# First key tile loaded and last store issued from ScalarE's queue, last token tile copied by two engines

## The chip, the core and the metric

The kernel runs on one core of a Trainium2 chip. A core has five engines that run side by side: TensorE (PE in the profile, its weight loads PEld) multiplies matrices into the eight banks of PSUM, VectorE (DVE) and ScalarE (ACT) read those banks and write SBUF, GpSimd (POOL) works from SBUF to SBUF, and SyncE (SP) issues DMAs. A semaphore lets an instruction of one engine wait for one of another. SyncE and ScalarE can each issue DMAs to a queue of their own; the packets of both are moved by the core's 16 DMA engines. The metric is the time of one execution on the device, in microseconds (us), smaller is better.

## The reference, cut to what matters

```python
# q, k, v: 2 x 8 heads x 768 tokens x 64
keep   = (pos_k < 4) | (0 <= pos_q - pos_k < 128)      # 4 sink tokens and a window of 128
a      = softmax(where(keep, q @ k.T / 8, -1e9))
x      = (a @ v)  as 2 x 768 x 512
# mixer 1 (rank 32, 2048 hidden channels)
u      = x + (x.T @ U @ V).T
x      = u + relu(u @ w_ch1) @ w_ch2
# mixer 2 (256 token channels, 1536 hidden channels)
u      = x + (relu(x.T @ w_tok1) @ w_tok2).T
out    = u + relu(u @ w_ch1) @ w_ch2                    # 2 x 768 x 512, fp32
```

## The kernel before

All five engines walk through one list of steps, `plan`, and each issues its own part of every step in the order of that list. No scheduler moves anything: the order of the code is the order on each engine, and semaphores do the rest. The tokens of a batch are six tiles of 128 (`NQ` = 6, `P` = 128), so there are twelve (`NTILES`), and tile T of q, k or v is a 128 x 512 fp32 block of 256 KB, gathered from eight heads in runs of 64 numbers (256 bytes).

The plan begins with `("qT", 0), ("kT", 0), ("qsplit", 0), ("ksplit", 0)` and then `("qT", 1)`. For "qT" and "kT", TensorE turns a tile of q or k in four 128 x 128 pieces by products with the identity (L1408). Around them it runs products of the identity with itself whose result nobody reads (`keep_busy`, L1393: eight before tile 0 of q, six before tile 1, two before the first scores). ScalarE and VectorE then split the turned keys into a high and a low part (`k_hi` at L946 and L947 by ScalarE, `k_lo` at L565 by VectorE), and TensorE forms the scores of the first head from them (L1431). From there each head needs scores, the masked maximum (VectorE, L1156), the exponential (ScalarE, L908), a turn of the probabilities (L1441) and the product with the values (L1461).

SyncE issues every DMA. Its program begins with the loads of tile 0 of q (L675) and of k (L677), tile 0 of v (L683), tile 1 of q and k, and then a wait for GpSimd before eight small loads of the sink values (L717). ScalarE's first instruction of work is the table load ahead of L946, once the keys of tile 0 have been turned.

The plan ends with the second half of batch 1 in mixer 2. Its three token tiles (i = 0, 1, 2) are summed up in three PSUM banks by the matmuls of L1635, and the last chunk's nine matmuls finish tile 0, then 1, then 2. VectorE copies each finished bank to `o_stage` (L1332), the very last one in two halves of 256 columns (L1332 and L1334), and SyncE stores each: L737 for two whole tiles and the first half of the last, L743 for its second half. `store` waits for `m_drained` or `last_drained`, which VectorE's copies raise; at the very end SyncE waits for `out_stored` and `last_stored`, which the stores raise when they have landed.

Of the kernel before, what the change touches and what calls it, by code (L numbers as in the profile page):

```python
# [5 lines left out]
def attention_then_two_mixers(  # L6
# [307 lines left out]
    with ExitStack() as ctx:  # L314
# [347 lines left out]
        T_RAW = {T1: 0, T2: 1, T3: 2, T4: 3}  # L662
        T_SUMMED = {T1: 2, T2: 6, T3: 5, T4: 7}

        block = ctx.enter_context(nc.Block())

        @block.sync
        def _(sp):
            def heads(x, T):
                return x[T // NQ, :, T % NQ * P:(T % NQ + 1) * P, :].rearrange("h p d -> p h d")  # L670

            def load_qk(T):
                if T >= 2:
                    sp.wait_ge(tp_ready, tp_at["kT", T - 2] + 1)
                sp.dma_start(q_nat[:, T % 2, :].rearrange("p (h d) -> p h d", h=H), heads(q, T)) \  # L675
                  .then_inc(q_loaded[T % 2], 16)
                sp.dma_start(k_nat[:, T % 2, :].rearrange("p (h d) -> p h d", h=H), heads(k, T)) \  # L677
                  .then_inc(k_loaded[T % 2], 16)

            def load_v(T):  # L680
                if T >= 3:
# [47 lines left out]
            def store():  # L729
                nonlocal stored  # L730
                use, b, t = stores.pop(0)
                cols = slice(0, DM // 2 if stored == NTILES - 1 else DM)
                if copied_by_act(use[0]):
                    sp.wait_ge(y_copied, use[1] + 1)
                else:
                    sp.wait_ge(m_drained, drained_at[use] + 1)
                sp.dma_start(out[b, t * P:(t + 1) * P, cols], o_stage[:, stored % 3, cols]) \  # L737
                  .then_inc(out_stored[stored % 3], 16)
                stored += 1
                if stored == NTILES:  # L740
                    cols = slice(DM // 2, DM)
                    sp.wait_ge(last_drained, 1)
                    sp.dma_start(out[b, t * P:(t + 1) * P, cols], o_stage[:, (stored - 1) % 3, cols]) \  # L743
                      .then_inc(last_stored, 16)

            for s in plan:
                if s[0] == "kT" and s[1] + 2 < NTILES:
# [145 lines left out]

        @block.scalar
        def _(act):
            def high_of(key, rows, dst, func):
                act.wait_ge(m_ready, m_at[key] + 1)
                nc.scalar.activation(dst, m_tile(key)[0:rows, 0:dst.shape[-1]], func).then_inc(hi_ready, 1)
# [14 lines left out]
            for s in plan:  # L913
# [111 lines left out]
                elif s[0] == "tsplit":  # L1025
                    _, layer, b, n = s
                    part = (T1, T2, T3, T4)[n]
                    act.wait_ge(t_summed, 7 * SEVEN.index((layer, b)) + T_SUMMED[part])
                    nc.scalar.activation(b_hi[:, part], t_raw[:, T_RAW[part]], ACT.Copy).then_inc(t_high, 1)
                elif s[0] == "wsplit":  # L1030
                    at = s[1]
                    raw, hi = w1_raw[:, at % 2], a_hi[at % 2]
                    act.wait_ge(w1_loaded[at % 2], 16 * (at // 2 + 1))
                    if at >= 2:
                        act.wait_ge(p_ready, 7 * (at - 1))
                    nc.scalar.activation(hi[:, A11:A12 + 1].rearrange("p a k f -> p (a k) f"), raw[:, :, 0:P],
                                         ACT.Copy).then_inc(w1_high, 1)
                    act.wait_ge(w1_summed, 4 * at + 2)
                    nc.scalar.activation(hi[:, S3:A22 + 1].rearrange("p a k f -> p (a k) f"), raw[:, :, P:2 * P],
                                         ACT.Copy).then_inc(w1_high, 1)  # L1040
                    act.wait_ge(w1_summed, 4 * (at + 1))
                    nc.scalar.activation(hi[:, S1:S4 + 1].rearrange("p a k f -> p (a k f)"),
                                         w1_sums[:, :, :, :].rearrange("p a k f -> p (a k f)"),
                                         ACT.Copy).then_inc(w1_high, 1)
                elif copied_by_act(s) and ends(s):
                    for i in range(TPH):
                        act.wait_ge(m_ready, m_at[s[:4], i] + 1)
                        act.wait_ge(out_stored[i], 16)
                        nc.scalar.activation(o_stage[:, i, :], m_tile((s[:4], i))[:, :], ACT.Copy).then_inc(y_copied, 1)
                elif s[0] == "s1":  # L1050
                    at = pair_at[s[1:]]
                    act.wait_ge(p_ready, 7 * at + 1)
                    if at:
                        act.wait_ge(c12_low, at)
                    nc.scalar.activation(first_copy, banks[Z_BANKS[s[1:3]][0]][:, 0:HALF], ACT.Copy) \
                      .then_inc(p1_copied, 1)
                elif s[0] == "s2":
                    _, layer, b, g = s
                    at = pair_at[s[1:]]
                    act.wait_ge(c22_ready, at + 1)  # L1060
                    nc.scalar.activation(y_part(2 * g + 1, 0), c22_sum, ACT.Relu).then_inc(c22_high, 1)
                    act.wait_ge(p_ready, 7 * at + 5)
                    nc.scalar.activation(hid_hi[:, 2 * g % 4, :], banks[Z_BANKS[s[1:3]][0]][:, 0:HALF], ACT.Relu) \
                      .then_inc(c11_high, 1)
                    act.wait_ge(c21_ready, at + 1)
                    nc.scalar.activation(hid_hi[:, (2 * g + 1) % 4, :], c21_sum, ACT.Relu).then_inc(c21_high, 1)
                    act.wait_ge(c12_ready, at + 1)
                    nc.scalar.activation(y_part(2 * g, 0), c12_sum, ACT.Relu).then_inc(c12_high, 1)

        @block.vector  # L1070
        def _(dve):
# [15 lines left out]
            for s in plan:  # L1087
# [229 lines left out]
                elif s[0] == "mm2" and ends(s):  # L1317
                    _, layer, b, half, f = s
                    for i in range(TPH):
# [3 lines left out]
                        if layer == 1:  # L1323
                            nc.vector.tensor_tensor(x_nat[:, b, t, :], y, x_nat[:, b, t, :], ALU.add) \
                              .then_inc(x2_added, 1)
                        else:
                            if stored == 0:
                                dve.wait_ge(V_split, 2)
                            if stored >= 3:
                                dve.wait_ge(out_stored[stored % 3], 16 * (stored // 3))  # L1330
                            cols = slice(0, DM // 2 if s == plan[-1] and i == TPH - 1 else DM)
                            nc.vector.tensor_copy(o_stage[:, stored % 3, cols], y[:, cols]).then_inc(m_drained, 1)  # L1332
                            if cols.stop < DM:
                                nc.vector.tensor_copy(o_stage[:, stored % 3, cols.stop:], y[:, cols.stop:]) \  # L1334
                                  .then_inc(last_drained, 1)
                            stored += 1

        @block.tensor
# [326 lines left out]
```

## Time and profile before

| | |
|---|---|
| median of 3 runs | 627.77 us (627.64 to 627.9) |
| the profiled execution's own time | 627.96 us |
| its span, first to last instruction | 626.0 us |
| granted TensorE clock, mean over the span | 1.00 of full speed |
| TensorE busy | 614.5 us, 98% of the span |
| first slice of 40 (15.65 us), TensorE busy | 7 tenths |
| DMA engines, first slice | 8 tenths busy, 170 GB/s |
| bytes moved | 65.59 MB, 105 GB/s over the span |

The profile cuts the span into 40 slices and gives the busy share of each engine in tenths. TensorE has 9 in nearly all of them, 7 in the first and in the last. The change touches only those two ends, so they are read from the timeline, the chain of waits that ended last, and tables of short windows. The execution's own time is 1.96 us above its span, and 0.19 us above the median.

### The profile page before, as it was taken

To read this page: it belongs to the slowest core of one execution; us is meant where nothing else is said; L and a number is where in the kernel's file an instruction comes from. 1 tells how busy PE (TensorE), PEld (TensorE's weight loads), DVE (VectorE), ACT (ScalarE), POOL (GpSimd) and SP (SyncE) were. 2 spreads that over 40 slices of the span, in tenths; PEclk is the share of its full clock that TensorE was granted. 3 is DMA by queue.
4 is the path that set the end of the run, shared out by engine and by line. 5 is a ranking of instruction groups with operands and counts; after the bars stand their busy time and mean duration, and the time that the engine had idled before them with its cause. 6 is when DMAs were issued, how large, how long until landed. Compare 5 with 4: busy or idle time off the path is not lost.

```text
span 626.0 us, 10351 instructions
## 1 busy us (share of the span) xinstructions
PE 614.5 (98%) x3462; PEld 555.0 (89%) x3462; DVE 352.4 (56%) x756; ACT 324.3 (52%) x726; POOL 401.9 (64%) x425
## 2 busy tenths in 40 slices
PE   7999899999999999999999999999999999999997
PEld 6898799999999989999999888899998888999986
DVE  6777654564455636867567721585666227665411
ACT  4667665555545555645445444544453437454321
POOL 7776467988978685665756655567566537666352
PEclk9999999999999999999999999999999999999999
DMA  8482534453234425423232332422323433421142
GB/s 170 97 184 52 118 85 122 116 135 104 83 102 148 113 81 148 102 81 91 83 115 87 107 103 87 122 87 70 115 85 118 129 108 84 152 85 37 49 161 74
DMA packets 88467, 65.59 MB, mean 105 GB/s; under 512 B 43040, under 2 KB 72480, under 8 KB 88416
## 3 DMA queue, kind: packets, MB, share of 16 engines
q1 hardware_dynamic: 88416, 64.95, 37.1%
q8 instruction: 28, 0.46, 0.3%
q14 instruction: 23, 0.19, 0.1%
HBM read 61.52 MB, written 3.15 MB: 103 GB/s over the span
## 4 chain that ended last, share of the span: by engine, by line
PE 89%; DVE 3%; ACT 3%; issue 2%; POOL 2%; DMA 1%; DVEq 0%; ACTq 0%; SPq 0%
PE bank L1635 34%; PE bank L1385 23%; PE bank L1600 10%; PE bank L1461 5%; PE bank L1431 4%; PE bank L1564 3%; PE bank L1514 3%; PE bank L1441 2%; PE bank L1540 1%; PE bank L1408 1%; POOL w_lo L889 1%; PE bank L1627 1%; PE bank L1495 1%; ACT probs L908 1%; DMA k_nat<-in_k_dram 1%
## 5 line engine op out<-in xcount | busy, mean ns | idle before, releaser
L889 POOL TENSOR_TENSOR w_lo<-w_raw,w_hi 128x512 fp32r<-128x512 f32 (+1 forms) x158 | 210.4, 1339 | 137.9 <-ACT w_hi L922 136.9
L922 ACT ACTIVATE w_hi<-w_raw 128x512 fp32r<-128x512 f32 (+1 forms) x158 | 96.6, 618 | 53.9 <-PE bank L1635 36.9
L1635 PE MATMUL bank<-w_hi,hid_hi 128*128 128x512 f32 x216 | 86.4, 400 | 0.0
L1635 PE MATMUL bank<-w_hi,hid_lo 128*128 128x512 f32 x216 | 85.0, 394 | 0.0
L1635 PE MATMUL bank<-w_lo,hid_hi 128*128 128x512 f32 x216 | 84.8, 392 | 0.0
L908 ACT ACTIVATE probs<-masked,neg_max 128x264 f32<-128x264 f32 x96 | 49.5, 516 | 62.2 <-DVE neg_max L1156 61.6
L1635 PE MATMUL bank<-w_hi,y_hid 128*128 128x512 f32 x216 | 71.1, 394 | 0.2
L1156 DVE CUSTOM_DVE_ANT_0 masked<-bank,masks 128x264 f32<-128x264 f32 x96 | 41.1, 428 | 28.1 <-PE bank L1431 25.2
L1461 PE MATMUL bank<-v_nat,probs_T 128*128 128x64 f32 x352 | 50.2, 261 | 0.4 <-ACT probs_T L970 0.4
L1461 PEld LDWEIGHTS bank<-v_nat,probs_T 128*128 128x128 f32 x352 | 47.9, 190 | 1.8 <-ACT probs_T L970 1.1
L1635 PEld LDWEIGHTS bank<-w_hi,y_hid 128*128 128x128 f32 x216 | 40.6, 188 | 9.5 <-POOL w_lo L889 1.5
L1635 PEld LDWEIGHTS bank<-w_hi,hid_lo 128*128 128x128 f32 x216 | 40.5, 188 | 8.9
L1385 PE MATMUL bank<-b_hi,a_hi_even 128*128 128x384 f32 x140 | 47.2, 337 | 0.1
L1385 PE MATMUL bank<-b_hi,a_lo_even 128*128 128x384 f32 x140 | 47.0, 336 | 0.0
L1385 PE MATMUL bank<-b_hi,a_lo_odd 128*128 128x384 f32 x140 | 47.0, 336 | 0.0
L1385 PE MATMUL bank<-b_hi,a_hi_odd 128*128 128x384 f32 x140 | 47.0, 336 | 0.0
L1385 PE MATMUL bank<-b_lo,a_hi_odd 128*128 128x384 f32 x140 | 46.9, 335 | 0.0
L1385 PE MATMUL bank<-b_lo,a_hi_even 128*128 128x384 f32 x140 | 46.9, 335 | 0.0
L1635 PEld LDWEIGHTS bank<-w_lo,hid_hi 128*128 128x128 f32 x216 | 40.6, 188 | 6.8
L1635 PEld LDWEIGHTS bank<-w_hi,hid_hi 128*128 128x128 f32 x216 | 40.8, 189 | 6.6
L1600 PE MATMUL bank<-uT_hi,w_hi 128*128 128x384 f32 x128 | 45.3, 354 | 0.7 <-DVE uT_lo L1083 0.5
L1600 PE MATMUL bank<-uT_lo,w_hi 128*128 128x384 f32 x128 | 43.2, 338 | 0.0
(178 smaller groups left out, 1496.7 us busy)
## 6 DMA issues: line engine op xcount, KB each, us to landing
w_raw<-in_moe_w_ch_dram SPq DMA_DIRECT2D x144, 256.0 KB, 2.7
w_raw<-in_moe_w_ch_dram SPq DMA_DIRECT2D x20, 512.0 KB, 3.5
q_nat<-in_q_dram SPq DMA_DIRECT2D x12, 256.0 KB, 3.2
k_nat<-in_k_dram SPq DMA_DIRECT2D x12, 256.0 KB, 4.0
v_nat<-in_v_dram SPq DMA_DIRECT2D x12, 256.0 KB, 4.2
out_dram<-o_stage SPq DMA_DIRECT2D x11, 256.0 KB, 3.4
w_raw<-in_moe_w_tok_dram SPq DMA_DIRECT2D x6, 256.0 KB, 2.6
w_raw<-in_moe_w_tok_dram SPq DMA_DIRECT2D x8, 192.0 KB, 2.3
```

The costliest lines, as they stand in the source:

```text
L889: nc.gpsimd.tensor_tensor(w_lo[:, split % NW, 0:n], w_raw[:, split % NR, 0:n], w_hi[:, split % NW, 0:n].bitcast(f32), ALU.subtract) \
L908: nc.scalar.activation(probs[:, u % 4, :], masked[:, u % 3, :], ACT.Exp, bias=neg_max[:, u % (2 * H):u % (2 * H) + 1], scale=-1.0, accum_o ...
L922: nc.scalar.activation(w_hi[:, split % NW, 0:n], w_raw[:, split % NR, 0:n], ACT.Copy) \
L1156: nc.vector.tensor_tensor_reduce(out=masked[:, u % 3, :], in0=s_slots(u)[0][:, 0:NK], in1=masks[:, mask_of(T), :], scale=1.0, scalar=3.0e3 ...
L1385: last = mm(bank[:, 0:HALF], w[at % 2][:, a, k, :], u[:, b_part, k, :], start=(first and n == 0), stop=(n == 5), skip_group_check=True)
L1431: last = mm(bank[:, 0:NK], queries, keys(ks, T, h // 2, h % 2), start=(n == 0), stop=(n == len(passes) - 1))
L1441: last = nc.tensor.transpose(tp_banks[tp_bank_of[s]][:, j * P:(j + 1) * P], probs[:, u % 4, col:col + P], ident[:, :])
L1461: last = mm(o_bank(T)[:, h * D:(h + 1) * D], probs_T[:, u % 2, j * P:(j + 1) * P], v_nat[:, tile % 3, h * D:(h + 1) * D], start=(h == 0 an ...
L1514: last = mm(m_tile(use)[:, :], w[:, slot, cols], x[:, t % 2, :], start=(t == 0 and n == 0), stop=(t == NQ - 1 and n == 2), skip_group_chec ...
L1564: last = mm(m_tile((s[:4], d))[:, 0:HALF], tok[:, g, rows], w[:, slot, 0:HALF], start=False, stop=(g == KG - 1 and n == 2), skip_group_che ...
L1600: last = mm(m_tile(use)[:, 0:HALF], w[:, slot, rows], u[:, kk, cols], start=(n == 0), stop=(n == 3 * KD - 1))
L1635: last = mm(m_tile(use)[:, :], stationary, w[:, slot, :], start=False, stop=(final and n == 2), skip_group_check=True)
```

## The change

Three edits at the two ends of the program:

1. The load of tile 0 of k moves from SyncE's program to the head of ScalarE's. SyncE goes on from tile 0 of q straight to tile 0 of v.
2. The last token tile is split by partitions and no longer by columns: VectorE copies partitions 0 to 63 (all 512 columns), ScalarE partitions 64 to 127, each from the same PSUM bank.
3. SyncE stores the first 64 rows and ScalarE's queue the other 64, after a wait on `last_drained`, which ScalarE's own copy raises.

```diff
 def load_qk(T):
     ...
-    sp.dma_start(k_nat[:, T % 2, :].rearrange("p (h d) -> p h d", h=H), heads(k, T)) \
-      .then_inc(k_loaded[T % 2], 16)
+    if T:
+        sp.dma_start(k_nat[:, T % 2, :].rearrange("p (h d) -> p h d", h=H), heads(k, T)) \
+          .then_inc(k_loaded[T % 2], 16)
...
 def store():
     ...
-    cols = slice(0, DM // 2 if stored == NTILES - 1 else DM)
+    rows = P // 2 if stored == NTILES - 1 else P
     ...
-    sp.dma_start(out[b, t * P:(t + 1) * P, cols], o_stage[:, stored % 3, cols]) \
+    sp.dma_start(out[b, t * P:t * P + rows, :], o_stage[0:rows, stored % 3, :]) \
       .then_inc(out_stored[stored % 3], 16)
     stored += 1
-    if stored == NTILES:
-        cols = slice(DM // 2, DM)
-        sp.wait_ge(last_drained, 1)
-        sp.dma_start(out[b, t * P:(t + 1) * P, cols], o_stage[:, (stored - 1) % 3, cols]) \
-          .then_inc(last_stored, 16)
...
 @block.scalar
 def _(act):
+    nc.scalar.dma_start(k_nat[:, 0, :].rearrange("p (h d) -> p h d", h=H), heads(k, 0)) \
+      .then_inc(k_loaded[0], 16)
...
+    elif s == plan[-1]:
+        n, rows, key = NTILES - 1, slice(P // 2, P), (s[:4], TPH - 1)
+        act.wait_ge(m_ready, m_at[key] + 1)
+        act.wait_ge(out_stored[n % 3], 16 * (n // 3))
+        nc.scalar.activation(o_stage[rows, n % 3, :], m_tile(key)[rows, :], ACT.Copy) \
+          .then_inc(last_drained, 1)
+        act.wait_ge(last_drained, 1)
+        t = NQ * P - P // 2
+        nc.scalar.dma_start(out[s[2], t:t + P // 2, :], o_stage[rows, n % 3, :]).then_inc(last_stored, 16)
...
-    cols = slice(0, DM // 2 if s == plan[-1] and i == TPH - 1 else DM)
-    nc.vector.tensor_copy(o_stage[:, stored % 3, cols], y[:, cols]).then_inc(m_drained, 1)
-    if cols.stop < DM:
-        nc.vector.tensor_copy(o_stage[:, stored % 3, cols.stop:], y[:, cols.stop:]) \
-          .then_inc(last_drained, 1)
+    rows = slice(0, P // 2 if s == plan[-1] and i == TPH - 1 else P)
+    nc.vector.tensor_copy(o_stage[rows, stored % 3, :], y[rows, :]).then_inc(m_drained, 1)
```

SyncE's program at its start, before (L675 loads q, L677 k, L683 v, L717 the sinks):

```order
L667 UNCONDITIONAL_BRANCH [waits barrier_Pool_Activation_PE_DVE_SP_release]
L675 DMA q_nat<-in_q_dram 128x8x64
L677 DMA k_nat<-in_k_dram 128x8x64
L683 DMA v_nat<-in_v_dram 128x8x64
L675 DMA q_nat<-in_q_dram 128x8x64
L677 DMA k_nat<-in_k_dram 128x8x64
L717 DMA o_stage<-in_v_dram 4x2x64 [waits vsink_zeroed]
```

The same place after the change:

```order
L670 UNCONDITIONAL_BRANCH [waits barrier_Pool_Activation_PE_DVE_SP_release]
L675 DMA q_nat<-in_q_dram 128x8x64
L684 DMA v_nat<-in_v_dram 128x8x64
L675 DMA q_nat<-in_q_dram 128x8x64
L678 DMA k_nat<-in_k_dram 128x8x64
L718 DMA o_stage<-in_v_dram 4x2x64 [waits vsink_zeroed]
```

Tile 0 of k has left the queue, and v and the second q and k stand one place further ahead. ScalarE's program at its start, after the change:

```order
L890 UNCONDITIONAL_BRANCH [waits barrier_Pool_Activation_PE_DVE_SP_release]
L892 DMA k_nat<-in_k_dram 128x8x64
L945 ACT_TABLE_LOAD [waits tp_ready]
L945 ACTIVATE k_hi<-bank 64x4x3x4 [waits khi_zeroed]
L946 ACTIVATE k_hi<-bank 64x4x128
```

The load stands first; the table load keeps its place behind the wait for the turned keys (`tp_ready`). SyncE's program at its end, before:

```order
L710 DMA w_raw<-in_moe_w_ch_dram 128x512 [waits wlo_ready]
L737 DMA out_dram<-o_stage 128x512 [waits m_drained] x2
L737 DMA out_dram<-o_stage 128x256 [waits m_drained]
L743 DMA out_dram<-o_stage 128x256 [waits last_drained]
L314 UNCONDITIONAL_BRANCH [waits out_stored2,last_stored,out_stored1,out_stored0]
```

And ScalarE's program at its end, after the change (L921 rounds weight chunks, with nothing behind its last one before):

```order
L921 ACTIVATE w_hi<-w_raw 128x512 [waits chunk_done,w_loaded0]
L921 ACTIVATE w_hi<-w_raw 128x512 [waits chunk_done,w_loaded1]
L1048 ACTIVATE o_stage<-bank 64x512 [waits out_stored2,m_ready]
L1052 DMA out_dram<-o_stage 64x512 [waits last_drained]
L314 UNCONDITIONAL_BRANCH
```

The second half of the last store has left SyncE for ScalarE, with the copy ahead of it.

## Rows read from the trace of the kernel before

**Rows 1.** From the page: the chain that ended last, shares of the span by engine.
```profile
PE 89%; DVE 3%; ACT 3%; issue 2%; POOL 2%; DMA 1%; DVEq 0%; ACTq 0%; SPq 0%
```

**Rows 2.** The chain in order of time, 0 to 14 us: start us, us, what.
```profile
1.31 4.04 DMA k_nat<-in_k_dram
...
5.39 1.13 PE bank L1408 x4
...
6.60 1.28 ACT L946
...
8.69 0.80 DVE k_lo L565 x2
```

**Rows 3.** Timeline, SyncE's queue at the start: start us, us, instruction.
```profile
0.81 0.44 SPq L675 DMA_DIRECT2D q_nat<-in_q_dram  x1
1.31 0.57 SPq L677 DMA_DIRECT2D k_nat<-in_k_dram  x1
```

**Rows 4.** Timeline, 0 to 12 us, VectorE and TensorE; the releaser stands in brackets.
```profile
1.32 1.82 DVE L1073 MEMSET k_hi<- 128x2112 f32 x1 [1.32 <-PEq L1654]
...
4.19 1.11 PE L1408 MATMUL bank<-ident,q_nat 128*128 128x128 f32 x4 [0.63 <-DMA q_nat<-in_q_dram]
...
6.30 1.49 PE L1393 MATMUL bank<-ident 128*128 128x128 f32 x6
...
7.80 1.11 PE L1408 MATMUL bank<-ident,q_nat 128*128 128x128 f32 x4
...
10.86 0.60 PE L1408 MATMUL bank<-ident,k_nat 128*128 128x128 f32 x4
```

**Rows 5.** Windows, three of five from 2.0 to 4.5 us; the last column is GB/s.
```profile
2.00:2.50 0.50, 0.50 (x4) 0.50 (x3) 0.50 (x1) 0.00 (x0) 0.50 (x1) 1.00 0.50 116
2.50:3.00 0.50, 0.50 (x4) 0.50 (x4) 0.50 (x1) 0.00 (x0) 0.50 (x1) 1.00 1.06 242
...
4.00:4.50 0.50, 0.31 (x2) 0.31 (x3) 0.24 (x1) 0.00 (x0) 0.50 (x2) 1.00 1.29 234
```

**Rows 6.** Timeline of the end: VectorE's last copies, three of SyncE's last four stores.
```profile
622.03 0.33 SPq L737 DMA_DIRECT2D out_dram<-o_stage  x1
...
621.99 1.10 DVE L1332 COPY o_stage<-bank 128x512 f32<-128x512 f32 x2
623.01 0.41 DVE L1334 COPY o_stage<-bank 128x256 f32<-128x256 f32 x1
...
623.12 0.42 SPq L737 DMA_DIRECT2D out_dram<-o_stage  x1
623.59 0.46 SPq L743 DMA_DIRECT2D out_dram<-o_stage  x1
```

**Rows 7.** Windows of the end, four of ten from 622.75 us on; GB/s last.
```profile
622.75:623.00 0.25, 0.00 (x0) 0.00 (x0) 0.25 (x1) 0.00 (x0) 0.00 (x0) 1.00 0.49 188
...
624.00:624.25 0.25, 0.00 (x0) 0.00 (x0) 0.00 (x0) 0.00 (x0) 0.00 (x0) 1.00 0.98 373
...
624.50:624.75 0.25, 0.00 (x0) 0.00 (x0) 0.00 (x0) 0.00 (x0) 0.00 (x0) 1.00 1.06 344
...
625.00:625.25 0.25, 0.00 (x0) 0.00 (x0) 0.00 (x0) 0.00 (x0) 0.00 (x0) 1.00 0.23 70
```

**Rows 8.** By line: min/median/max ns of one; for stores, issue to landing in us.
```profile
L1332 DVE COPY o_stage<-bank x9: 424/691/692, 480.3 to 622.7; 128x512 f32<-128x512 f32 x8, 128x256 f32<-128x256 f32 x1
...
L947 ACT ACTIVATE k_hi<-bank x2: 579/580/580, 8.0 to 8.7; 64x512 fp32r<-64x512 f32 x2
...
DMA to landing us min/median/max: 1.9/1.9/1.9
```

**Rows 9.** Timeline, 12.5 to 21 us: a head's pace on TensorE, and VectorE's longest step.
```profile
13.27 0.33 PE L1461 MATMUL bank<-v_nat,probs_T 128*128 128x64 f32 x2
...
13.92 0.36 PE L1461 MATMUL bank<-v_nat,probs_T 128*128 128x64 f32 x2
...
17.04 1.62 DVE L1095 TENSOR_TENSOR v_sink<-o_stage,v_sink 32x512 fp32r<-32x512 f32 x1
```

More of the change, by code:

```diff
@@ L663, in attention_then_two_mixers, with heads @@
         T_SUMMED = {T1: 2, T2: 6, T3: 5, T4: 7}
+        def heads(x, T):
+            return x[T // NQ, :, T % NQ * P:(T % NQ + 1) * P, :].rearrange("h p d -> p h d")
         block = ctx.enter_context(nc.Block())
@@ L668, in _ @@
         def _(sp):
-            def heads(x, T):
-                return x[T // NQ, :, T % NQ * P:(T % NQ + 1) * P, :].rearrange("h p d -> p h d")
             def load_qk(T):
```

## The prediction, made before the changed kernel ran

> **What bounds the kernel now.** First the page: TensorE carries 89% of the chain that ended last, DMA only 1% of it [rows 1]. So nearly all of the 626.0 us of span is matmul time that this change doesn't touch. What is left is short: the stretch before TensorE is fed, and the stretch after its last matmul. I read these from the chain of waits in order of time, then the timeline of the first 12 us and of the last 5 us, and for the DMA engines the tables of short windows.
>
> At the start the chain is: the load of tile 0 of k, issued at 1.31 and used at 5.39; its turn on TensorE, 1.13 us; the table load on ScalarE, 1.28 us from 6.60; the split of the keys on ScalarE and VectorE (four instructions in two pairs, the first from 8.69 to 9.49), which releases the first scores [rows 2]; and from there mostly TensorE. A delay of the turned keys moves everything behind it, and a gain does too, as long as something else isn't late next. At the end the chain leaves TensorE at about 622.65, where the last copy can begin (two copies end at 623.09, the second is 0.42 long [rows 6]), goes through VectorE's copy and the stores, and closes when the last store has landed: issued at 623.59 [rows 6], landed 1.9 us later [rows 8], which is 625.5 of 626.0.
>
> **The loads at the start.** What is removed is one place in SyncE's queue: v moves up into k's place, and k is issued by ScalarE, not at 1.31 but as soon as ScalarE runs. When that is, no row of ScalarE tells; SyncE's first instruction starts at 0.81 [rows 3] and VectorE's first, which waits for nothing either, at 1.32 [rows 4]. So k is issued between 0.5 us earlier and at the same time.
>
> The issue isn't what the load waits for, though. Adding up the windows from 2.0 us on (116, 242, 269, 275, 234 GB/s for 0.5 us each, the first two and the last of them in rows 5), the DMA engines have moved the 262 KB of q at about 3.3 us and the 524 KB of q and k at about 4.3 us. TensorE starts on q at 4.19 [rows 4] and on k at 5.39 [rows 2]. So each tile is used some 0.9 to 1.1 us after its last byte, and k's 4.04 us from issue to use are mostly the queue of bytes: q's first, then its own. With k on a second queue the bytes are no fewer; only their order can change. Three orders are possible, and the trace of before, where one queue carries everything, shows none of them apart:
> - Shared: both queues feed the engines in turn. Both tiles are complete when 524 KB have moved, if they start together. That is at 4.3 us as before, or about 0.3 us earlier if the slow first window (116 GB/s, against 242 in the next) is filled by k: 0.5 us times about 130 GB/s is 65 KB, at 270 GB/s 0.25 us. If k starts 0.5 us late, v takes the other share once q is done; q is then complete after 58 + 2 x 204 = 466 KB, at about 4.05, and k after 58 + 524 = 582 KB, at about 4.55. With 0.9 to 1.1 us on top, TensorE gets q at 4.9 to 5.4, and k at 5.0 to 5.6.
> - In order of issue: as before, 4.19 and 5.39.
> - Better than before: q is not held up at all, and k comes much sooner.
>
> Now TensorE. It turns q first, by the plan, then k. A turn of four takes 0.91 us from its start to the next instruction's start at this point: k starts at 5.39 and the group behind it at 6.30 [rows 2, 4]. In the shared order k is therefore no earlier than 0.91 us after q: 5.8 to 6.2, or when it has landed itself, which is sooner. I take q at 5.05, about the middle of the two shared cases, and so k at 5.96 in place of 5.39: **+0.57 us**. The cover that is lost here is the 0.5 us in which k's bytes came in beside q's turn. The table load can't hide any of it, since it stands behind the wait for the turned keys, on the same engine. Bounds: below, q at 4.19 and k right behind its turn, at 5.10, is -0.29 us; above, q at 5.4 is +0.9 us. The middle case is nearest to the rows in one respect: the engines are full (share 1.06 to 1.29) from 2.5 us on [rows 5], so who shares them gives time to the other.
>
> The other steps there: the DMA instruction costs ScalarE about 0.44 to 0.57 us [rows 3], hidden because ScalarE has no work before 6.6 us. SyncE reaches the sink loads 0.6 us earlier (k's 0.57 [rows 3]) but waits there for GpSimd as before, so what lies behind doesn't move. VectorE's work on q (two instructions on 128 x 512, 0.69 us each as in rows 8) ends with q at 5.05 at about 7.6, before the keys are split: hidden. Tile 1 of q starts its turn at 7.80, and the whole row of five tiles is as long in bytes as before, so it lands as before; with k's turn from 5.96, the six idle products behind it and that turn end by about 9.6, and the first scores move from 9.5 to 10.1 anyway: hidden.
>
> The Trainium skill speaks against this edit. Its page "DMA: Bandwidth & Descriptors", section "Queues, rings and completion order", says that each DMA engine takes turns between the queues that it has work for, packet by packet; and its section "Issuing engines are not separate DMA queues" says that issuing from several engines saves only the time of issuing. By the first the shared order holds, and by both k gains nothing from a queue of its own. The trace of before can't confirm either, since no second queue is in it.
>
> **The end.** Before, the last tile is copied in two halves of 256 columns (0.42 and 0.41 us) and stored by issues at 623.12 and 623.59; the second one waited for SyncE, busy until 623.54 (623.12 + 0.42), not for its copy, done at 623.42 [rows 6]. After, VectorE's half has 64 partitions but all 512 columns, and such a copy goes by columns: 0.69 us for 512 [rows 8]. It starts at 622.67 and ends at 623.36. ScalarE's takes 0.58 us for 64 x 512 from PSUM [rows 8] and ends at 623.25 or so. Both stores are issued at 623.3 to 623.4, on two engines: about **0.2 us** earlier than 623.59. The semaphore wait of ScalarE on its own copy delays nobody, since nothing is queued behind its store. That the two engines read one bank at once has a row: ScalarE's second `k_hi` row, from 8.7, runs beside VectorE's from 8.69 in the same bank and takes 580 ns as the first did [rows 2, 8].
>
> But the first half isn't stored at 623.12 any more, and the DMA engines are full here. From 622.87 to about 625.06 they move 786 KB without a pause, at 360 to 385 GB/s for the two whole tiles and 324 to 344 for the last one with its runs of 1 KB [rows 7]. The last bytes move 1.47 us after the last issue, while the first ones of a store need about 0.84 (622.03 to 622.87) [rows 6, 7]: the last half stands in a queue. After the change the two whole tiles are through at 624.26; the last tile's stores, issued at 623.39, are ready at 624.23, just in time; its 262 KB in runs of 2 KB take 0.69 us at 380 GB/s and end at 624.95, **0.11 us** earlier than now. Bounds: if the issue alone counted, -0.2 us; if the second queue has a slower start, or reading 64 partitions at a time costs the engines as much as runs of 1 KB do, up to +0.2 us. I take -0.11, since the full windows are what the rows show.
>
> The same page of the Trainium skill says, under "Rules for kernel authors", that two transfers to disjoint halves of the partitions aren't worth it, because they share the same DMA engines. By that rule this edit would bring nothing by itself. The estimate above credits it only with the longer runs; without them the sum would be 0.1 us higher.
>
> **The sum.** +0.57 - 0.11 = +0.46 us. On the profiled execution, 627.96, that is 628.4, with a span of 626.5; it is 0.19 above the median of the runs, so for the median 627.77 + 0.46 = **628.2**.
>
> **Between the ends** the same instructions run in the same order, but they meet in another phase. One example of what that is worth: VectorE's step on the sink values at 17.04 takes 1.62 us [rows 9] where other copies of 512 columns take 0.69 [rows 8], and it is in the chain. A shift by half a microsecond can cost or give back some 0.5 us here. This goes into the range, not into the sum.
>
> **The rivals.**
> - Order of issue (25%): the second queue's bytes come behind q's as before, or v's extra share makes up for the earlier issue. Front 0, end -0.11: 627.7. For it: both queues might be filled through one place, and the first window, at half rate, looks like filling rather than moving.
> - k truly sooner (15%): q unharmed, k at 5.10, and the end at its best: -0.29 - 0.2 = -0.5 us, 627.3. For it: the half empty first window, which a second queue might fill. Against it: full engines from 2.5 us on. More than this isn't to be had at the start, since TensorE needs 0.91 us for q first.
> - Slower by a clock step (8%): all turns before 9.2 us go at the pace of 1.2 GHz (0.91 us for four), the same turn at 10.86 takes 0.60 us in all [rows 4]: the engine has gone to 2.4 GHz in between. Before it had a pause of 0.63 us ahead of q's turn. With q at 5.05 the pause is 1.5 us, and the rise could come later, with the heads' work begun at half pace. A head takes 0.65 us of TensorE there (13.27 to 13.92) [rows 9]; each one at half pace costs another 0.65. It decides from two heads on; with three it is 0.46 + 1.95 = +2.4, so 630.2. Against it: the granted clock reads 1.00 in all these windows, so the profile doesn't place the rise.
> - The shared case itself has 52%.
>
> **How the numbers follow.** The likeliest case gives 628.2; its own range, with the bounds of both ends and the phase, is 627.6 to 629.0. With the order of issue and most of the gain case the range is 627.1 to 629.1. A measurement can tell about 0.2%, 1.26 us, from no change. No case but the clock step reaches that on the slow side, together with a bad phase on the shared one: 10%. On the fast side it would take twice the best sum: 4%. The rest, 86%, is no change.
>
> **What would show it.** In the profile after: ScalarE's DMA at 0.8 to 1.3 us; TensorE's first turn of q at 4.9 to 5.3 with a wait on its load, k's 0.91 us behind it; the first pair of L565 ending at 10.1 in place of 9.49. If q still starts at 4.19, the shared order is wrong. At the end: two stores issued within 0.1 us of each other, 0.7 us after the last matmul, and all bytes through 2.3 us after that matmul. What would make the sum wrong: a second queue that changes the total rate of small packets, or a phase effect of over 0.5 us in the attention's first heads.

## The result, and the profile after

| | before | after |
|---|---|---|
| median of 20 runs each | 627.78 us (627.33 to 628.95) | 628.78 us (628.38 to 629.76) |
| ratio after / before | | 1.0016, 95% interval 1.001 to 1.0022 |
| span of the profiled execution | 626.0 us | 626.8 us |
| last matmul to end of span | 3.36 us | 3.93 us |

The changed kernel is 0.16% slower: 1.00 us by the medians, where +0.46 was forecast. It lies within the stated range (627.1 to 629.1) and within 0.2% of before. One thing has to be known to read all medians here: the executions of most of these kernels fall in two groups, the second some 0.8 to 0.9 us above the first, and a median jumps when the share of the second group changes. One profiled execution of the second kind is shown below; the profiles put it down to the moment at which TensorE goes to its higher pace.

The start, in the timeline of after, 0 to 12 us. These rows stand against [rows 3, 4]:

```profile
0.81 0.45 SPq L675 DMA_DIRECT2D q_nat<-in_q_dram  x1
0.81 0.48 ACTq L892 DMA_DIRECT2D k_nat<-in_k_dram  x1
...
4.79 1.11 PE L1413 MATMUL bank<-ident,q_nat 128*128 128x128 f32 x4 [1.23 <-DMA q_nat<-in_q_dram]
...
5.70 1.06 PE L1413 MATMUL bank<-ident,k_nat 128*128 128x128 f32 x4
...
6.84 1.28 ACT L945 ACT_TABLE_LOAD   x1 [6.84 <-PE bank L1413]
```

ScalarE issues k's load at 0.81, half a microsecond earlier than SyncE did. q is used at 4.79 in place of 4.19, and k's turn starts 0.91 us behind it, at 5.70 in place of 5.39. The turn is over at 6.77 and not at 6.52, and the table load starts 0.24 us later (6.84 for 6.60 [rows 2]). All that follows is 0.24 us later as well: TensorE's last matmul ends at 622.87, against 622.64.

Why q is late is told by the packets of each queue. From the view of the DMA queues of after, up to 3.0, 3.5, 4.0 and 4.5 us (q1 is SyncE's queue, q10 ScalarE's; the columns are packets, MB, share):

```profile
q1 hardware_dynamic: 607, 0.16, 44.7%
q10 hardware_dynamic: 67, 0.02, 5.0%
...
q1 hardware_dynamic: 889, 0.23, 49.3%
q10 hardware_dynamic: 318, 0.08, 17.9%
...
q1 hardware_dynamic: 1049, 0.26, 46.3%
q10 hardware_dynamic: 734, 0.19, 33.0%
...
q1 hardware_dynamic: 1271, 0.32, 48.4%
q10 hardware_dynamic: 1030, 0.26, 39.6%
```

A tile is 1024 packets of 256 bytes. Up to 3.0 us the second queue has moved 67, although its load was issued in the same instant as q's, whose queue had 607. From 3.0 us on it moves 251, 416 and 296 packets in each half microsecond while the first moves 282, 160 and 222. So q pays for k: its last 400 packets took until about 3.9 us, where they were through at 3.3 before. And k is through only at 4.5, no earlier than in SyncE's queue. The other kernels bear this out. In the six profiled executions with a load on the second queue q is used at 4.55 to 5.14, in the eight without one at 4.10 to 4.35.

The end, in the timeline of after from 622 us, to be read against [rows 6]:

```profile
622.90 0.59 ACT L1048 ACTIVATE o_stage<-bank 64x512 f32<-64x512 f32 x1 [7.47 <-PE bank L1640]
...
623.53 0.57 ACTq L1052 DMA_DIRECT2D out_dram<-o_stage  x1
...
623.62 0.54 SPq L738 DMA_DIRECT2D out_dram<-o_stage  x1
```

and the windows of after (GB/s last), to be read against [rows 7], with the two halves' time from issue to landing:

```profile
624.25:624.50 0.25, 0.00 (x0) 0.00 (x0) 0.00 (x0) 0.00 (x0) 0.00 (x0) 1.00 0.92 344
624.50:624.75 0.25, 0.00 (x0) 0.00 (x0) 0.00 (x0) 0.00 (x0) 0.00 (x0) 1.00 0.09 25
624.75:625.00 0.25, 0.00 (x0) 0.00 (x0) 0.00 (x0) 0.00 (x0) 0.00 (x0) 1.00 1.01 238
625.00:625.25 0.25, 0.00 (x0) 0.00 (x0) 0.00 (x0) 0.00 (x0) 0.00 (x0) 1.00 0.83 156
625.25:625.50 0.25, 0.00 (x0) 0.00 (x0) 0.00 (x0) 0.00 (x0) 0.00 (x0) 1.00 0.98 262
625.50:625.75 0.25, 0.00 (x0) 0.00 (x0) 0.00 (x0) 0.00 (x0) 0.00 (x0) 1.00 0.96 369
...
out_dram<-o_stage ACTq DMA_DIRECT2D x1, 128.0 KB, 2.4
out_dram<-o_stage SPq DMA_DIRECT2D x1, 128.0 KB, 2.6
```

Both copies and both issues came as forecast, 0.66 and 0.75 us after the last matmul. Their bytes did not. After the two whole tiles the engines stand still for a quarter of a microsecond, and then the last 262 KB take from 624.75 to about 625.8 us, the first 0.7 us of it at 156 to 262 GB/s, where the last tile of before moved at 324 to 344 without a pause [rows 7]. The halves come one after the other: the view of the DMA queues has ScalarE's (q10) up to about 625.4 and SyncE's (q1) behind it. Packets, MB and share of the engines' time, from 624.7 to 625.0, 625.0 to 625.3, and 625.4 to 625.6 us:

```profile
q10 hardware_dynamic: 29, 0.06, 84.4%
...
q10 hardware_dynamic: 28, 0.06, 99.8%
...
q1 hardware_dynamic: 34, 0.07, 89.2%
```

Shared out over 16 engines, a 2 KB packet of ScalarE's half keeps its engine busy for 0.14 to 0.17 us and one of SyncE's for 0.08. Before, the last store landed 1.9 us after its issue [rows 8]; now it is 2.4 and 2.6. From the last matmul to the end of the span that makes 0.57 us of the 0.8.

### The profile page after: what moved, and what is told of

Read it like the earlier page. It is cut to its first block, busy times and chain, and to the rows that moved or that the text cites. A ratio compares the mean times of both kernels' runs of the same rounds, so it can differ in the third digit from the quotient of the medians.

```text
span 626.8 us, 10352 instructions
## 1 busy us (share of the span) xinstructions
PE 614.2 (98%) x3462; PEld 555.2 (89%) x3462; DVE 352.4 (56%) x755; ACT 324.9 (52%) x727; POOL 401.9 (64%) x425
## 4 chain that ended last, share of the span: by engine, by line
PE 89%; DVE 3%; ACT 3%; issue 2%; POOL 2%; DMA 1%; ACTq 0%; DVEq 0%
PE bank L1640 34%; PE bank L1390 23%; PE bank L1605 10%; PE bank L1466 5%; PE bank L1436 4%; PE bank L1569 3%; PE bank L1519 3%; PE bank L1446 2%; PE bank L1413 2%; PE bank L1545 1%; POOL w_lo L885 1%; PE bank L1632 1%; PE bank L1500 1%; ACT probs L907 1%; DVE b_lo L1262 1%
## 5 line engine op out<-in xcount | busy, mean ns | idle before, releaser
L921 ACT ACTIVATE w_hi<-w_raw 128x512 fp32r<-128x512 f32 (+1 forms) x158 | 96.6, 618 | 54.3 <-PE bank L1640 36.2
```

What stands on the lines that cost most here:

```text
L921: nc.scalar.activation(w_hi[:, split % NW, 0:n], w_raw[:, split % NR, 0:n], ACT.Copy) \
```

## The experiments

All ran beside the kernel before, 11 times each. Medians of before were 627.81 (with the first four), 628.35 (the next four) and 627.81 (the last four); the 628.35 means that more of its executions fell in the second group there (17 of 33, against 6 and 8 in the other two sets), not that the kernel changed. The ratios, with their 95% intervals, are not quotients of the two medians, which jump between the groups (for front_only the quotient is 1.0017 and the ratio 1.0009). For the ends I therefore read two differences in one trace: the time at which k has been turned (before 6.52), and last matmul to end of span (before 3.36).

### One end at a time

front_only has the load on ScalarE's queue, and the end as before:

```diff
+ if T:
      sp.dma_start(k_nat[...], heads(k, T))
...
+ nc.scalar.dma_start(k_nat[:, 0, :]..., heads(k, 0)).then_inc(k_loaded[0], 16)   # head of ScalarE's program
```

> The kernel before with only the load of tile 0 of k moved to ScalarE's queue. In the trace of the whole change k's turn on TensorE ended 0.25 us later (6.77 for 6.52). Theory A (the two ends add up): the front's delay is carried to the end unchanged, span 626.25 and median 0.25 us above before. Rival B (the delay is swallowed by a later wait, and all of the loss is made at the end): span within 0.1 us of before. Rival C (the mere use of a second queue costs time outside the span as well): own time less span 0.1 us larger than before's 1.96.

Measured: median 628.85 (627.91 to 629.38), ratio 1.0009 (1.0 to 1.0018). Five of the 11 executions are at 627.91 to 628.32 with spans of 625.9 to 626.3 (the like of before: 625.7 to 626.1), six at 628.85 to 629.38. So the shorter group is about 0.25 us above before's, which is theory A for that group; the median itself is 1.04 us above before's and not 0.25, since six of 11 are in the longer group. Own time less span was 1.98 us, so C is out. Last matmul to end is 3.36 us, as before. The profiled execution is one of the longer ones, and its chain of waits, in order of time, shows what that is:

```profile
5.14 1.98 PE bank L1412 x8
...
9.29 0.81 DVE k_lo L565 x2
...
10.23 1.80 PE bank L1435 x6
```

The two tiles are turned at 5.14 to 7.12, 0.6 us later than before. The scores of the first two heads then take 1.80 us for six products, where before three of them stood at 0.65 in the chain, at 10.39. In its timeline a 128 x 264 product runs at a pitch of 0.22 us until 14.3 us, and of 0.12 from there on. The load made 0.6 us of this execution's 1.4 (k turned 0.6 later, first scores at 10.23 for 9.63); the other 0.8 is what is left, and I put it down to the late rise of the pace. That is the rival named in the prediction, at less than half its price. VectorE, ScalarE and GpSimd, and not TensorE, carry the chain from 12.0 us on, which would explain the lower price; that is argued from this one profile.

The other profiles agree on what sets the groups apart. In eleven of the fourteen profiled executions the first scores already run at the pitch of 0.12 us, and all eleven are of the shorter kind. In the three others the rise comes during the first scores or after them (front_only, early_table, early_table_front), and each of these is among the longer executions of its kernel.

tail_only leaves the start alone and has the new copies and stores:

```diff
- stores of 128 rows x columns 0:256 and 256:512, both by SyncE
+ stores of 64 rows x 512 columns, rows 0:64 by SyncE, rows 64:128 by ScalarE
```

> The kernel before with only the last tile's new copy and stores; the start is untouched. Theory A: from the end of the last matmul to the end of the span 3.9 us as in the whole change, in place of 3.35, so span 626.55 and median 0.55 us above before. Rival B (the end costs nothing by itself, the second queue had been started at the front): span 626.0. In the trace: a gap in the bytes after the two whole tiles, then ScalarE's 128 KB at about 210 GB/s alone, then SyncE's.

Measured: median 628.44 (628.23 to 629.61), ratio 1.0012 (1.0003 to 1.0021), span 626.4, last matmul to end 3.89 us (622.51 to 626.4). Theory A. The stores are issued at 623.16 and 623.25 and land 2.4 and 2.6 us later. So the end costs 0.53 us by itself, and the start 0.24. The 0.24 is a difference of two single profiles, and the first scores of the six kernels with the start as before lie between 9.51 and 9.76; what confirms its size is front_only's shorter group.

### What is slow at the end

> As tail_only, but both 64-row stores are issued by SyncE; ScalarE only copies. Theory Q (two queues delay each other: a store issued on one waits for the other's to be set up): with one queue the first byte comes 0.85 us after its issue, no gap, and the span is 626.0 to 626.2. Theory P (half the partitions are slow: a store of 64 rows moves at about 210 GB/s whatever the queue): each 128 KB takes 0.6 us, span 626.4 to 626.6 as with two queues.

```diff
- nc.scalar.dma_start(out[rows 64:128], o_stage[64:128, ...])
+ sp.wait_ge(last_drained, 1)
+ sp.dma_start(out[rows 64:128], o_stage[64:128, ...])          # SyncE issues both, ScalarE only copies
```

Measured: median 628.7, ratio 1.0015 (1.0006 to 1.0023), span 626.9, last matmul to end 4.2 us. Theory Q has fallen: with one queue it is slower still, and by 0.3 us slower than theory P had it. The timeline of SyncE and the windows (GB/s last) of this kernel:

```profile
623.45 0.53 SPq L737 DMA_DIRECT2D out_dram<-o_stage  x1
624.02 0.59 SPq L742 DMA_DIRECT2D out_dram<-o_stage  x1
...
624.25:624.50 0.25, 0.00 (x0) 0.00 (x0) 0.00 (x0) 0.00 (x0) 0.00 (x0) 1.00 0.29 99
624.50:624.75 0.25, 0.00 (x0) 0.00 (x0) 0.00 (x0) 0.00 (x0) 0.00 (x0) 1.00 0.42 106
624.75:625.00 0.25, 0.00 (x0) 0.00 (x0) 0.00 (x0) 0.00 (x0) 0.00 (x0) 1.00 1.11 246
625.00:625.25 0.25, 0.00 (x0) 0.00 (x0) 0.00 (x0) 0.00 (x0) 0.00 (x0) 1.00 0.69 156
625.25:625.50 0.25, 0.00 (x0) 0.00 (x0) 0.00 (x0) 0.00 (x0) 0.00 (x0) 1.00 0.98 238
```

The pause (no bytes from 624.4 to 624.6) and the low rate are both there, on one queue, and now for both halves. A store of 64 rows takes SyncE 0.53 to 0.59 us to issue, one of 128 rows 0.33 to 0.46 [rows 6]. One queue is slower than two here for two reasons that the rows show and don't weigh: the second store is issued 0.6 us after the first, and its bytes move at 156 to 246 GB/s where SyncE's half in after had 369.

> The kernel before, but the second half of the last store (128 rows, columns 256 to 511) is issued by ScalarE's queue, right after VectorE's second copy; copies as before. Issue at 623.45 in place of 623.59. Theory Q: the second queue's store starts late, 1.2 us or more after its issue, and the span grows by 0.1 to 0.3 us. Theory P: nothing is slow with 128 partitions, the span is as before or 0.1 us shorter.

```diff
- sp.wait_ge(last_drained, 1);  sp.dma_start(out[..., 256:512], o_stage[..., 256:512])
+ act.wait_ge(last_drained, 1); nc.scalar.dma_start(out[..., 256:512], o_stage[..., 256:512])
```

Measured: median 627.83, ratio 0.9999 (0.999 to 1.0008), last matmul to end 3.41 us. A second queue costs the end nothing when its store has 128 partitions, and gives nothing either, although its issue comes 0.1 us sooner: the bytes run at 332 to 393 GB/s without a break, and a half lands 2.1 us after its issue. Theory Q's 0.1 to 0.3 us didn't come. This bears out the step of the prediction by which the full engines and not the issue set the end.

> The kernel before, but VectorE copies the last tile in one piece (128 partitions, 512 columns, 0.69 us) and SyncE stores it in one DMA of 256 KB. Theory P (a store of 64 rows is what is slow): no store of 64 rows, first byte about 0.85 us after the issue at 0.72 us after the last matmul, then 370 to 390 GB/s; last matmul to end of span 3.25 to 3.4 us (before 3.36), median within 0.1 us of before. Rival O (the loss came from giving up the early issue of the first half): the engines run dry after the two whole tiles and the end is 0.3 us or more longer.

```diff
- VectorE copies columns 0:256, then 256:512; two stores
+ VectorE copies all 512 columns; one store of 128 rows x 512
```

Measured: median 627.83 (627.59 to 628.72), ratio 0.9997 (0.9988 to 1.0005), last matmul to end 3.27 us. Rival O has fallen: giving up the early first half costs nothing. From the windows of this kernel:

```profile
624.00:624.25 0.25, 0.00 (x0) 0.00 (x0) 0.00 (x0) 0.00 (x0) 0.00 (x0) 1.00 0.94 344
624.25:624.50 0.25, 0.00 (x0) 0.00 (x0) 0.00 (x0) 0.00 (x0) 0.00 (x0) 1.00 1.06 393
624.50:624.75 0.25, 0.00 (x0) 0.00 (x0) 0.00 (x0) 0.00 (x0) 0.00 (x0) 1.00 1.05 393
624.75:625.00 0.25, 0.00 (x0) 0.00 (x0) 0.00 (x0) 0.00 (x0) 0.00 (x0) 1.00 0.81 303
```

These are the rates that the prediction had put down for the changed kernel, with the last byte at about 624.95, its own figure.

> Copies as in the kernel before (VectorE, two column halves, done 0.75 us after the last matmul), then two stores of 64 rows each, both by SyncE. ScalarE has no part in it, and no two engines read one bank. Theory P: each store takes SyncE 0.54 to 0.59 us to issue, the bytes move at about 200 GB/s, and last matmul to end is 4.2 us as in rows_on_sp (before 3.36). Rival S (two engines copying from one bank, or ScalarE's part, is what hurts): 3.4 to 3.6 us.

```diff
  VectorE copies columns 0:256, then 256:512
- sp.dma_start(out[..., 0:256], ...);      sp.dma_start(out[..., 256:512], ...)
+ sp.wait_ge(last_drained, 1)
+ sp.dma_start(out[rows 0:64], ...);       sp.dma_start(out[rows 64:128], ...)
```

Measured: median 628.95 (628.47 to 629.81), ratio 1.0013 (1.0004 to 1.0022), last matmul to end 4.3 us, issues of 0.54 and 0.60 us, bytes at 187 to 246 GB/s. ScalarE and the shared bank have no part here, and it is as slow as rows_on_sp. Theory P stands: the shape of the store, 64 partitions, is the loss. Its mechanism stays open. It isn't the length of the runs, which is 2 KB in one_store too, nor the queue. One row speaks against a plain limit of the partitions: in after, SyncE's half, which came through second, moved at 369 GB/s by itself (625.50 to 625.75), and in tail_only it moved at 361. Six of the eight stores of 64 rows in these profiles were slow, and these two were not. The start and the rate may have two causes. In the pause the engines have nothing to do (share 0.09), so the store reaches them late: about 1.2 us after its issue, where the first of before's last stores took some 0.84 [rows 6, 7]. While the slow halves move, the engines are busy (0.83 to 1.01 in after) and each packet takes them longer. No run here tells whether the number of partitions counts or the number of packets that each engine gets, or why the second half of two queues was fast.

The Trainium skill had this case: its page "DMA: Bandwidth & Descriptors", section "Rules for kernel authors", tells not to split a transfer by halves of the partitions and to use one of 128, since the halves share the same engines. The advice holds here, and more strongly than its reason: not a split without gain, but 0.5 us lost.

### Who shares the engines at the start

> The kernel before with tile 0 of v, in place of k, loaded by ScalarE's queue; SyncE issues q and k as before, the end is untouched. Theory F (a second queue's bytes are moved in turn with the first's, whatever they are): v takes half the rate from the moment its bytes come, q is used at about 4.8 as with k on the second queue, and k, behind q on SyncE's queue, when nearly all 786 KB have moved: at 6.2 to 6.5 in place of 5.39. Span 626.7 to 627.0 in the shorter group of executions. Rival O (order of issue): q and k as before, span 625.9.

```diff
- sp.dma_start(v_nat[tile 0], ...)
+ nc.scalar.dma_start(v_nat[tile 0], ...)                       # head of ScalarE's program; k stays with SyncE
```

Measured: median 629.69 (628.73 to 630.2), ratio 1.0025 (1.0017 to 1.0034), spans of the shorter group 626.9 to 627.3 (five of 11; the other six have 627.7 to 628.4). From its timeline:

```profile
4.78 1.12 PE L1412 MATMUL bank<-ident,q_nat 128*128 128x128 f32 x4 [1.22 <-DMA q_nat<-in_q_dram]
6.66 1.11 PE L1412 MATMUL bank<-ident,k_nat 128*128 128x128 f32 x4 [0.77 <-DMA k_nat<-in_k_dram]
```

q is used at 4.78, as with k on the second queue, and k at 6.66, a little past the range: the third tile's bytes, which nobody needs before 13 us, were moved in turn with the first two. Theory F holds, and order of issue is ruled out. This is also what the Trainium skill says on its page "DMA: Bandwidth & Descriptors", section "Queues, rings and completion order": the engines take turns between the queues. The traces agree from 3.0 us on, with one addition: up to then the turns were far from even (607 packets to 67 in after, 538 to 29 in front_only, 619 to 74 in v_on_act).

### The table load, and TensorE's pace

The chain of before has a load of 1.28 us between the turned keys and their split. The next kernel brings it forward by a copy of four numbers, whose result nobody reads:

```diff
 def _(act):
+    act.wait_ge(ident_ready, 2)
+    nc.scalar.activation(temps[:, 0, 0:4], ident[:, 0:4], ACT.Copy)
```

> The kernel before plus one tiny ScalarE copy (4 columns) right at its start, so that the table load of 1.28 us is done while the loads are under way and no longer stands between the turned keys and their split. Theory A (the delay or gain of the turned keys is carried to the end until TensorE's own queue is the bound): the keys are split 1.3 us earlier, but TensorE's queue (turn of q's tile 1, landed at 7.75, and two idle products) holds the first scores until about 9.2, so the gain is 0.4 us: median 627.4. Rival B (a shift at the start is swallowed later): within 0.1 us of before. If the gain is carried in full it would be 1.28 us.

Measured: median 627.04 (626.75 to 627.38), ratio 0.9981 (0.9972 to 0.999). Twice the forecast gain: 0.8 us of span against before's shorter group. The first scores came at 9.14 as forecast, but the second head's did not have to wait for its own keys any more (9.76 for 10.39), which I had not counted. The median of before that ran beside it was 628.35, so the two medians are 1.3 us apart; the ratio amounts to 1.2 us, and part of both is before's longer group. Now the chain is TensorE alone up to the first scores:

```profile
5.52 1.11 PE bank L1410 x4
6.64 1.28 PE bank L1395 x6
...
7.94 1.12 PE bank L1410 x4
9.06 0.43 PE bank L1395 x2
9.48 0.45 PE bank L1433 x3
```

> early_table with tile 0 of k on ScalarE's queue as well. The k turn ends 0.25 us later than without, as in the whole change, but the table load no longer stands behind it, and TensorE's own queue (turn of q's tile 1, two idle products) holds the first scores until 9.1 to 9.5. Theory A (a delay counts only where it ends last): the same as early_table, median 627.0 within 0.1. Rival B (a delay at the start always counts): 627.3.

Measured: median 627.25 (626.71 to 627.58), ratio 0.9985 (0.9976 to 0.9994). Its spans are 624.8 to 625.5, those of early_table 624.8 to 625.4, with means of 625.18 and 625.13. The 0.25 us that the same load cost in front_only's shorter group isn't to be seen. This favours theory A, by which the load on the second queue costs something only because the table load stands behind it. The cover itself is not shown: in the profiled execution q was used at 4.55 and k's turn was over at 6.52, no later than early_table's (6.64). The medians alone, 0.2 us apart with intervals of 0.1%, would not decide between A and B.

> As front_only, with twelve idle products ahead of q's first turn in place of eight (0.85 us more work, ending at about 4.4, before q lands at 4.8). Six of the 11 executions of front_only were about 1 us longer than the other five, and the profiled one of them shows TensorE at its lower pace until after the first scores. Theory H (the longer pause ahead of q's turn makes that late rise more frequent): at most 2 of 11 executions in the longer group, median 628.05. Rival C (the rise falls where it falls, whatever the pause): again a third to a half of the executions at 629.0, median between 628.1 and 629.

```diff
-    BUSY_BEFORE = {("qT", 0): 8, ("qT", 1): 6, ("scores", 0): 2}
+    BUSY_BEFORE = {("qT", 0): 12, ("qT", 1): 6, ("scores", 0): 2}
```

Measured: median 627.72 (627.36 to 630.06), ratio 0.9997 (0.9988 to 1.0005). Seven of 11 executions have spans of 625.5 to 625.8, shorter than forecast, three have 626.1 to 626.2, and one 627.2. Rival C, with a third to a half of them at 629.0 us, has fallen. By front_only's measure one of 11 is in the longer group (630.06 us), which is within theory H's two. In its timeline TensorE is at the higher pace already when q comes:

```profile
4.79 0.66 PE L1412 MATMUL bank<-ident,q_nat 128*128 128x128 f32 x4 [0.38 <-DMA q_nat<-in_q_dram]
5.46 0.66 PE L1412 MATMUL bank<-ident,k_nat 128*128 128x128 f32 x4
```

k has been turned at 6.12, 0.4 us before the kernel before had it, although q is used as late as in after (4.79).

> early_table with ten idle products ahead of q's first turn in place of eight (they end at 3.98, before q lands at 4.15). In front_busy's profile the twelve brought TensorE to its higher pace before q's turn (0.66 us for four in place of 1.11). Theory H (more idle products make the rise earlier): the turns take 0.66 us, and the first scores start at about 8.8 in place of 9.14; median 626.6. Rival C (where the rise falls doesn't depend on them): as early_table, 627.0.

Measured: median 626.43 (626.17 to 627.43), ratio 0.9978 (0.9969 to 0.9987), span 624.4. **This version beats both kernels**, by 1.4 us against before's median, which is 0.2%. Theory H is borne out in the result and missed in one step: q's turn, from 4.11, still took 1.05 us, and only k's took 0.66. k has been turned at 5.97 and the first scores start at 8.35; the chain goes through q's tile 1, landed at 7.67, which no earlier split of the keys can move.

> front_busy with the early table load: k on ScalarE's queue, twelve idle products, the table loaded at the start. Theory H: turns at the higher pace, k turned at 6.1, split at once, first scores held by q's tile 1 (landed at 7.85) until about 8.7; median 626.6. Against front_busy (627.72) that is 1.1 us less, since there the table load ended last (first scores at 9.23). If the late bytes of q were what counts, it would stay 0.2 us above early_table_busy.

Measured: median 626.71 (626.31 to 627.4), ratio 0.9979 (0.997 to 0.9988), span 624.7. In this profile q's turn at 4.66 was still at the lower pace (1.11 us for four), behind the same twelve idle products that brought the higher pace in front_busy, so twelve of them don't ensure it. k was turned at 6.64 and not at 6.1, and the second head's scores came at 9.22 where early_table_busy had them at 8.80. It is 0.3 us above early_table_busy, close to the 0.2 us named for the case in which q's late bytes count again. Whether they do, or whether this is the pace, one profile can't say.

## Why the prediction was right, point by point

- **What bounds the kernel**: right. All of the change is in the first 7 us and the last 4; TensorE's stretch in between starts 0.24 us later and ends 0.23 us later.
- **When ScalarE issues**: at 0.81, the earlier of the two bounds. 0.5 us of earlier issue bought k nothing: it was through at 4.5 us, since the load waits for bytes, as argued.
- **The shared order (52%)**: right, shown by the packets of the two queues and by v_on_act.
- **Its size**: q used at 5.05, k's turn at 5.96, +0.57 were forecast; 4.79, 5.70 and +0.24 to +0.31 were measured in after, 5.14, 6.05 and +0.6 in the profiled execution of front_only. The term was about twice too large for the shorter executions. The sum shared the rate evenly from the first byte; in fact q had the engines nearly to itself until 3.0 us. The 0.91 us from q's turn to k's was exact, and the turn itself was 0.06 us shorter than before (1.06 us for the last four, with no wait in between).
- **The end, -0.11 us**: wrong in sign; +0.57 was measured, and +0.53 in tail_only. The copies (0.68 and 0.59 us) and the issues held. The claim that full engines set the end holds for stores of 128 rows (cols_on_act, one_store); in after the engines stood still for a while first, and all bytes were through 2.9 us after the last matmul and not 2.3. The step that failed is the rate: "its 262 KB in runs of 2 KB take 0.69 us at 380 GB/s". They took 1.05 us (624.75 to 625.80), after a pause of 0.25 that the prediction didn't have: it let the first bytes come 0.84 us after the issue, and they came after 1.2. The bound of +0.2 us for "reading 64 partitions at a time" was too narrow by a factor of three. No row of before had a DMA with 64 rows, so the nearest rows were no bound at all for it.
- **The rule of the Trainium skill weighed there**: I let it stand for "no gain" and kept the sum; it should have widened the range on the slow side.
- **The clock rival**: the late rise is real, and whether the change makes it more frequent stays open. The second group holds 6 of 20 executions of after, 6 of 11 of front_only and, with q as late as in after, 6 of 11 of v_on_act, together 18 of 42; and 48 of 174 of all kernels with the start as before, where it swings from 6 to 17 of 33 for one and the same kernel. That difference is not clear of chance. Its price is 0.8 us, not 2.0.
- **The sum**: +0.46 forecast, +0.8 by the spans and +1.00 by the medians. Two errors, +0.3 at the start and -0.7 at the end, partly made up for each other, so that the total came as near as it did is in part luck. The right range rests on the matmul time that the change doesn't touch and on wide bounds, and not on the sum's terms. Of the 0.2 us between the two measures, 0.1 comes from the profiled execution of before, which lies 0.18 us above its median where that of after lies 0.08 above. The other 0.1 lies outside the spans (2.06 for 1.96 us in the profiled pair); over all 20 executions of after its median is 1.92, so it looks like scatter.
- **The phase**: the 0.5 us allowed for it was not needed in the profiled pair. The 0.24 us came through 616 us of work unchanged.

## What to carry to other kernels

In this kernel a load that ends last gained nothing from a queue of its own while the DMA engines were full: the second queue only took time from what is needed first. So look at whether the engines are full, and if they are, put the load needed first alone in front, and everything that isn't urgent behind it in the same queue. Split a last tile by columns or not at all, but not a store by half the partitions. And before moving bytes, look at what stands behind the wait in the chain: the table load and TensorE's pace were worth 1.4 us here, the load's order at best 0.3 (the prediction's bound, which no run reached).

## What the runs showed of the hardware that I had not expected

- A store of 64 partitions x 2 KB takes 0.53 to 0.60 us to issue, more than one of 128 partitions x 2 KB (0.33 to 0.47), and its first byte comes about 1.2 us after its issue (before some 0.84). Six of eight moved at about 200 GB/s where the larger one moves at 344 to 393; the second of two from two queues moved at 361 and 369. Two of them from two queues come through one after the other.
- Two loads issued in the same instant (0.81 us) on two queues are not served alike: 607 packets to 67 by 3.0 us in after, 538 to 29 in front_only, 619 to 74 in v_on_act.
- The granted clock reads 1.00 in every window of the first 15 us, also where four 128 x 128 turns take 0.91 us and 128 x 264 products stand 0.22 us apart (front_only). The same take 0.49 us (front_busy, 5.46 to 5.95) and 0.12 us at the higher pace. That is a factor of nearly two, as between the levels of 1.2 and 2.4 GHz; the row of the clock doesn't show it.
